# Linear-plus-local attention and two dense layers: three value products a head into one PSUM bank, x scaled as it leaves PSUM, phi's max and sum in one VectorE instruction

**Trace summary.** The page is one execution under the profiler, slowest core; times in us unless marked ns, Lnnn a source line. Parts: engine busy times, 40 slices in busy tenths (PEclk is TensorE's granted clock), DMA queues, the critical chain, the costliest instruction groups (busy, mean ns, idle before and its releaser), DMA issues.

```text
span 1031.4 us, 13984 instructions
## 1 busy us (share of the span) xinstructions
PE 1011.6 (98%) x5216; PEld 821.3 (80%) x5216; DVE 630.2 (61%) x1170; ACT 320.5 (31%) x744; POOL 170.0 (16%) x239
## 2 busy tenths in 40 slices
PE   5999999999999999999999999999999999999998
PEld 2766667777888888888998888888888888888897
DVE  3888888888664444434445566755655655565565
ACT  5999999995322111111212233001000100100000
POOL 5478777771000000000000000000000000000000
PEclk8999999999999999999999999999999999999999
DMA  5353443411320000000000232000000100100010
GB/s 184 120 154 112 145 144 133 134 55 53 119 86 21 1 1 1 0 0 0 1 1 1 62 94 88 23 1 5 37 0 0 41 0 0 41 0 0 0 42 21
DMA packets 22017, 49.49 MB, mean 48 GB/s; under 512 B 5184, under 2 KB 5328, under 8 KB 21968
## 3 DMA queue, kind: packets, MB, share of 16 engines
q1 hardware_dynamic: 21968, 48.85, 14.5%
HBM read 44.04 MB, written 4.79 MB: 47 GB/s over the span
## 4 chain that ended last, share of the span: by engine, by line
PE 86%; ACT 7%; DVE 5%; issue 1%; DMA 0%; POOL 0%; DVEq 0%; ACTq 0%
PE ps L588 38%; PE ps L602 19%; PE ps L610 19%; ACT prob L736 3%; PE ps L474 3%; DVE x_all L1037 2%; PE ps L513 2%; PE ps L544 1%; ACT x_low L742 1%; PE ps L519 1%; DVE pt_lo L1004 1%; DVE neg_max L990 1%; PE ps L477 1%; ACT phi_exp L784 1%; DVE x_all L1044 1%
## 5 line engine op out<-in xcount | busy, mean ns | idle before, releaser
L588 PE MATMUL ps<-x_hi,w 128*128 128x512 f32 (+1 forms) x1280 | 362.7, 368 | 0.0
L588 PEld LDWEIGHTS ps<-x_hi,w 128*128 128x128 f32 x1280 | 232.9, 189 | 40.9
L588 PE MATMUL ps<-x_lo,w 128*128 128x512 f32 (+1 forms) x640 | 235.4, 368 | 0.0
L602 PE MATMUL ps<-h_hi,w 128*128 128x512 f32 (+1 forms) x640 | 181.2, 368 | 0.0
L610 PE MATMUL ps<-w,h_hi 128*128 128x512 f32 x576 | 177.6, 390 | 0.0
L588 PEld LDWEIGHTS ps<-x_lo,w 128*128 128x128 f32 x640 | 120.5, 188 | 20.0
L602 PEld LDWEIGHTS ps<-h_hi,w 128*128 128x128 f32 x640 | 116.1, 189 | 20.0
L1081 DVE CAST h_hi<-act_tmp 128x512 fp32r<-128x512 f32 (+1 forms) x160 | 64.1, 400 | 110.3 <-PE ps L602 58.5
L831 ACT ACTIVATE act_tmp<-ps 128x512 f32<-128x512 f32 (+1 forms) x80 | 44.4, 555 | 276.0 <-PE ps L588 276.0
L610 PEld LDWEIGHTS ps<-w,h_hi 128*128 128x128 f32 x576 | 107.2, 188 | 21.4
L602 PE MATMUL ps<-h_lo,w 128*128 128x512 f32 (+1 forms) x320 | 117.7, 368 | 0.0
(11 more groups left out here) (120 smaller groups left out, 1167.6 us busy)
## 6 DMA issues: line engine op xcount, KB each, us to landing
nat<-nat_in SPq DMA_DIRECT2D x16, 768.0 KB, 4.3
qk<-qk_t SPq DMA_DIRECT2D x16, 608.0 KB, 4.2
stage<-w_in SPq DMA_DIRECT2D x32, 256.0 KB, 2.7
stage<-w_out SPq DMA_DIRECT2D x32, 256.0 KB, 3.0
out<-rows_out SPq DMA_DIRECT2D x18, 256.0 KB, 2.1
r_rows<-r_dram SPq DMA_DIRECT2D x32, 128.0 KB, 2.7
r_rows<-r_dram SPq DMA_DIRECT2D x32, 16.0 KB, 2.7
r_dram<-r_turned SPq DMA_DIRECT2D x16, 4.5 KB
```

The lines of the kernel that those rows point to most:

```text
L588: mm = pe.matmul(ps[:, bank:bank + width], w[:, n, wp, 0, cols], xp[:, m, 0:width], start=(m == 0 and part == 0), stop=(m == KM - 1 and pa ...
L602: mm = pe.matmul(ps[:, Y_AT + 512 * m:Y_AT + 512 * m + width], w[:, n, wp, 1, cols], hp[:, n % 2, 0:width], start=(n == 0 and part == 0), ...
```

**Starting point.**

- median of 3 runs: 1032.41 us (1032.32 to 1033.41)
- profiled execution: 1033.18 us, span 1031.4 us
- busy, whole span: PE 98%, DVE 61%, ACT 31%, POOL 16%
- busy in 160 to 180 us: PE 19.78, DVE 17.51, ACT 18.62, POOL 14.77 us of 20
- granted PE clock: 0.79 in 10 to 20 us, 0.85 in 20 to 40 us, 1.00 from 40 us on
- ScalarE, x_low L742 and L747, once a pair: 914 and 375 ns
- ScalarE, phi L791, once a pair: 738 ns
- VectorE, x_all L1037 and L1044, twice a pair: 617 and 284 ns each
- GpSimd, phi sum L424 and x times r_rows L390, once a pair: 1562 and 1427 ns
- gate instructions (L966 to L980) on the chain: 15.37 to 18.25 us

**Computes.**

```python
# B, H, S, D = 4, 8, 576, 64; all float32
scores = where(causal, -1e9, (q @ k.T) / 8)          # per head
a      = softmax(scores)
local  = a @ v
q_p    = where(q > 0, q, exp(q) - 1) + 1             # phi
mem    = (q_p @ M_prev) / (q_p @ z_prev + 1e-6)
g      = sigmoid(beta)                               # per head
x      = g * mem + (1 - g) * local                   # -> 2304 tokens x 512
x      = elu(x @ w_in)  @ w_out                      # 512 -> 2048 -> 512
x      = hardswish(x @ w_in2) @ w_out2
```

**Modification.** The value products become three matmuls a head (rounded v by `pt_hi`, low v by `pt_hi`, rounded v by `pt_lo`). The stationary tile holds the head's 64 columns beside 64 zero columns, so both heads add into one bank, each in its own half of the rows. The memory products take a block-diagonal M for both heads, also in three matmuls. VectorE multiplies that bank by `r_rows` as it writes x; `x_low`, the halves' sums and the GpSimd multiplication are gone. The factors R are turned earlier, and written to DRAM so that each head is one row. The ring has three banks in place of two. phi's max and sum are one VectorE instruction. At the start the first load is split, and beta's load and the gate instructions come earlier.

```diff
-RING = (G, Q0, C00, C01, C10, R, C11, C2, C3, PHI, TAIL)
+RING = (G, Q0, C00, R, C01, C10, C11, C2, C3, PHI, TAIL)
+RING_BANKS = (5, 4, 7)
+X_AT = 512 * 6
...
+    def v_tile(u, part, a, t):
+        return v_split[:, u, t, part].rearrange("p z d -> p (z d)")[:, D * a:D * a + P]
...
+            PRODUCTS = ((0, pt_hi), (1, pt_hi), (0, pt_lo))
+            MEMORY_PRODUCTS = ((0, phi_t_hi), (1, phi_t_hi), (0, phi_t_lo))
...
             def times_v(p, t):
                 for a in range(2):
-                    for part, pt in enumerate((pt_hi, pt_lo)):
-                        mm = pe.matmul(ps[:, x_at(a) + P * t - P:x_at(a) + S - P], v_tile(u, a, t), blocks(pt, a, t, P * t, S), start=False, stop=False)
+                    for part, pt in PRODUCTS:
+                        mm = pe.matmul(ps[:, X_AT + P * t - P:X_AT + S - P], v_tile(u, part, a, t), blocks(pt, a, t, P * t, S), start=False, stop=False)
...
             def times_m(p):
-                for part, ph in enumerate((phi_t_hi, phi_t_lo)):
-                    for a in range(2):
-                        d = slice(D * a, D * a + D)
-                        mm = pe.matmul(ps[:, x_at(a):x_at(a) + S - P], m_tile(u, a)[d], ph[d, P:S], start=False, stop=(part == 1))
+                for x, (part, ph) in enumerate(MEMORY_PRODUCTS):
+                    mm = pe.matmul(ps[:, X_AT:X_AT + S - P], m_split[:, u, part], ph[:, P:S], start=False, stop=(x == 2))
...
-            def low_rows(p):
-                act.activation(x_low[D:P, :, P:S], heads[:, :, 0:S - P], ACT.Copy).then_inc(x_low_done, 1)
-            def low_first(p):
-                act.activation(x_low[D:P, :, 0:P], ps[D:P, at:at + 2 * P].rearrange("p (a q) -> p a q", a=2), ACT.Copy).then_inc(q0_low_done, 1)
...
-            def positive_q(p):
-                act.activation(phi[:, u], q, ACT.Relu).then_inc(phi_line_done, 1)
...
+            def phi_sum(p):
+                dve.scalar_tensor_tensor(out=phi[:, u], in0=q, scalar=0.0, in1=phi_exp[:, :, :], op0=ALU.max, op1=ALU.add).then_inc(phi_done, 1)
...
             def sum_x(p):
-                dve.wait_ge(x_low_done, p + 1)
-                for a in range(2):
-                    add = dve.tensor_tensor(x_all[D * a:D * a + D, at + P:at + S], ps[0:D, x_at(a):x_at(a) + S - P], x_low[D:P, a, P:S], ALU.add)
+                dve.wait_ge(memory_done, p + 1)
+                dve.wait_ge(r_loaded[u], 32 * (p // 2 + 1))
+                dve.tensor_tensor(x_all[:, at + P:at + S], ps[:, X_AT:X_AT + S - P], r_rows[:, u, P:S], ALU.mult).then_inc(x_summed, 1)
...
+            gates()
             for g in range(2, PAIRS + 2):
...
+                if is_pair(g - 2):
+                    phi_sum(g - 2)
...
-                if g == 2:
-                    gates()
```

More of the change, by code:

```diff
@@ L38 @@
 Q0 = 10
-RING = (G, Q0, C00, C01, C10, R, C11, C2, C3, PHI, TAIL)
-LAST_BANKS = {C00: 5, C01: 0, C10: 1, C11: 2, C2: 3, C3: 4, R: 3, PHI: 5, TAIL: 2}
-LAST_BEFORE = {C00: G, C3: Q0, R: C2, PHI: C00, TAIL: C11, Q0: C3}
+RING = (G, Q0, C00, R, C01, C10, C11, C2, C3, PHI, TAIL)
+RING_BANKS = (5, 4, 7)
+X_AT = 512 * 6
+LAST_BANKS = {C00: 5, R: 7, C01: 0, C10: 1, C11: 2, C2: 3, C3: 4, PHI: 5, TAIL: 7}
+LAST_BEFORE = {C00: G, R: TAIL, C3: Q0, PHI: C00, TAIL: R, Q0: C3}
 CHUNK = 512
@@ L128, in build @@
     phi = sb("phi", [2, QT, P])
-    v_split = sb("v_split", [2, QT, 2, 2, D], F32R)
-    m_split = sb("m_split", [2, 2, 2, D], F32R)
-    x_low = sb("x_low", [2, S])
+    v_split = sb("v_split", [2, QT, 2, 3, D], F32R)
+    m_split = sb("m_split", [2, 2, P], F32R)
     pt_hi = sb("pt_hi", [2 * PT_HEAD], F32R)
@@ L176, in ring_at @@
             return 512 * LAST_BANKS[C3]
-        return 512 * (4 + (len(RING) * p + RING.index(c)) % 2)
-    def x_at(a):
-        return 512 * (6 + a)
+        return 512 * RING_BANKS[(len(RING) * p + RING.index(c)) % len(RING_BANKS)]
     def x_all_at(p):
@@ L197, in build @@
     zeros_ready = semaphore("zeros_ready")
+    v_zeros = semaphore("v_zeros")
     masks_step = semaphore("masks_step")
@@ L203, in build @@
     q_scaled = semaphore("q_scaled")
+    first_loaded = semaphore("first_loaded")
+    first_scaled = semaphore("first_scaled")
     scored = [semaphore(f"scored{i}") for i in range(QT)]
@@ L214, in build @@
     q0_done = semaphore("q0_done")
-    x_low_done = semaphore("x_low_done")
-    q0_low_done = semaphore("q0_low_done")
     x_summed = semaphore("x_summed")
     q0_summed = semaphore("q0_summed")
-    x_stored = semaphore("x_stored")
     phi_exp_done = semaphore("phi_exp_done")
     q_negated = semaphore("q_negated")
-    phi_line_done = semaphore("phi_line_done")
     phi_done = semaphore("phi_done")
@@ L252, in v_raw, with v_heads @@
         return nat[:, u, 0:QT * P].rearrange("p (t a d) -> p t a d", t=QT, a=2)
[L254 to L258, removed]
+    def v_tile(u, part, a, t):
+        return v_split[:, u, t, part].rearrange("p z d -> p (z d)")[:, D * a:D * a + P]
+    def v_heads(u, part):
+        return v_split[:, u, :, part, 0:3:2]
     def rows_of(buf, i, a):
@@ L295, in spread_r @@
                 if p >= 2:
-                    sp.wait_ge(r_loaded[p % 2], 64 * (p // 2))
+                    sp.wait_ge(r_loaded[p % 2], 32 * (p // 2))
                 sp.wait_ge(rounded[R], p + 1)
-                sp.dma_start(r_dram[p % 2], r_turned[0:2 * FULL + 1, :]).then_inc(r_sent, 16)
-                sp.wait_ge(r_sent, 16 * (p + 1))
+                heads = r_dram[p % 2, :, 0:EDGE].rearrange("a (i q) -> a i q", i=FULL)
+                sp.dma_start(heads, r_turned[0:2 * FULL, :]).then_inc(r_sent, 16)
+                sp.dma_start(r_dram[p % 2, :, EDGE:S], r_turned[2 * FULL:2 * FULL + 1, :]).then_inc(r_sent, 16)
+                sp.wait_ge(r_sent, 32 * (p + 1))
                 if p >= 2:
-                    sp.wait_ge(x_stored, p - 1)
+                    sp.wait_ge(x_summed, p - 1)
+                    sp.wait_ge(q0_summed, p - 1)
                 for a in range(2):
[L303 to L308, removed]
+                    sp.dma_start(r_rows[D * a:D * a + D, p % 2, :], r_dram[p % 2, a:a + 1, :].to_broadcast([D, S])).then_inc(r_loaded[p % 2], 16)
+            sp.dma_start(qk[:, 0, EDGE:QCOLS + S], qk_t[0, :, EDGE:QCOLS + S]).then_inc(first_loaded, 16)
+            sp.dma_start(qk[:, 0, 0:EDGE], qk_t[0, :, 0:EDGE]).then_inc(qk_loaded[0], 16)
             load_nat(0)
-            sp.dma_start(beta_sb[:, :], beta.to_broadcast([P, H])).then_inc(beta_loaded, 16)
             load_qk(1)
@@ L372, in round_vm @@
                     pool.wait_ge(q0_done, p - 1)
-                m_raw = nat[:, u, 2 * QT * P + P:NAT].rearrange("p (a d) -> p a d", a=2)
-                pool.tensor_scalar(m_split[:, u, :, 0], m_raw, 1.0, 1.0, ALU.mult, ALU.mult).then_inc(vm_rounded, 1)
-                pool.tensor_copy(v_split[:, u, :, :, 0], v_raw(u)).then_inc(vm_rounded, 1)
+                if p == 0:
+                    pool.wait_ge(v_zeros, 1)
+                m_raw = nat[:, u, 2 * QT * P + P:NAT]
+                pool.tensor_scalar(m_split[:, u, 0], m_raw, 1.0, 1.0, ALU.mult, ALU.mult).then_inc(vm_rounded, 1)
+                pool.tensor_copy(v_heads(u, 0), v_raw(u)).then_inc(vm_rounded, 1)
             def low_vm(p):
                 u = p % 2
-                m_raw = nat[:, u, 2 * QT * P + P:NAT].rearrange("p (a d) -> p a d", a=2)
+                m_raw = nat[:, u, 2 * QT * P + P:NAT]
                 pool.wait_ge(vm_rounded, 2 * p + 2)
[L381 to L390, removed]
+                pool.tensor_tensor(m_split[:, u, 1], m_raw, m_split.bitcast(F32)[:, u, 0], ALU.subtract)
+                pool.tensor_tensor(v_heads(u, 1), v_raw(u), v_split.bitcast(F32)[:, u, :, 0, 0:3:2], ALU.subtract).then_inc(vm_split, 1)
             def phi_by_z(p):
@@ L418, in scale_phi @@
                 pool.tensor_tensor(ph, ph, f_nat[:, u, :].rearrange("p (x o) -> p x o", o=1).to_broadcast([P, 2 * QT, D]), ALU.mult).then_inc(phi_scaled, 1)
[L420 to L426, removed]
+            pool.memset(v_split.bitcast(F32)[:, :, :, :, 1], 0.0).then_inc(v_zeros, 1)
             pool.memset(prob[:, :, P_ALL - D:P_ALL], 0.0).then_inc(zeros_ready, 1)
+            pool.wait_ge(first_loaded, 16)
+            pool.tensor_scalar(qk[:, 0, EDGE:QCOLS], qk[:, 0, EDGE:QCOLS], -0.125, 1.0, ALU.mult, ALU.mult).then_inc(first_scaled, 1)
+            pool.wait_ge(qk_loaded[0], 16)
+            pool.tensor_scalar(qk[:, 0, 0:EDGE], qk[:, 0, 0:EDGE], -0.125, 1.0, ALU.mult, ALU.mult).then_inc(q_scaled, 1)
             for g in range(1, PAIRS + 2):
@@ L430, in _ @@
                     scale_q(g - 1)
-                if is_pair(g - 2):
-                    phi_sum(g - 2)
                 if is_pair(g - 3):
                     scale_phi(g - 3)
-                if is_pair(g - 4):
-                    store_x(g - 4)
                 if g in (8, 10, 12):
@@ L442, in _ @@
                     phi_by_z(g - 2)
-                if is_pair(g - 1):
-                    round_vm(g - 1)
                 if is_pair(g - 2):
```

(108 more changed lines are left out.)

**Forecast.** TensorE was taken to bound the pair loop, with about 13.7 us of its own work a pair. Added products, freed waits, start and last pair: 1032.4 + 27 - 5 - 4 - 1.5 = 1049 us, range 1040 to 1055.

**Effect.** Run time went up by 1.6%.

The changed kernel takes 1048.95 us (median of 4 runs, 1047.26 to 1049.68) against 1032.5 us before: a ratio of 1.0158, 95% interval 1.0146 to 1.0170, so 16.5 us slower. The profiled execution after took 1047.26 us, 14.1 us more than the profiled one of before. It was the shortest of the four and had the highest mean granted clock of TensorE (0.998, against 0.997 in the one of 1048.52 us and 0.995 in the other two).

The account below looks back on a forecast made before the run.

Parts of the forecast that it names:

- The rival: Pair loop: TensorE's packed records hide waits for ScalarE, so relieving it by 2.0 us a pair gives near 1023 us; faster 0.06.
- The added product: Value products in the pair loop: a third matmul adds about 0.89 us a head, 1.78 us a pair, on TensorE.
- The memory products: Pair loop: three full matmuls in turn replace 64-row ones side by side; about level, 0.1 us counted back.
- The waits that are freed: Pair loop: lighter ScalarE and the third ring bank free only waits, about 0.5 us in some ten pairs, 5 us.
- VectorE about even: Pair loop: VectorE about breaks even, two halves merged in each sum against the phi instruction taken from GpSimd.
- The start: Kernel start: gate instructions, which held the chain for 2.9 us, leave it; with the split first load, 4 us saved.
- The last pair: End of the pair loop: path through ScalarE's copy and two sums shorter by 1 to 2 us.

**Why the prediction was right, and which of its terms were off.**

The forecast was slower, 1049 us, because the added matmuls meet an engine that is already full; measured were 1048.95 us. The main cause is the third value product. With that product left out of the changed kernel the time is 1028.5 us, 20.4 us less and below the 1032.5 us of the kernel before; with that product alone added to the kernel before it is 1052.5 us, 20.3 us more. The rival, that TensorE's closely packed records hide waits for ScalarE and so the relief of ScalarE would win (1023 us), is refuted as a forecast of the time: ScalarE's share of the chain fell from 7% to 0% and its busy time by 30 us, yet a pair takes 15.07 us in place of 13.97 us. Its premise was partly so: there were hidden waits, but they were worth less than the added work.

That the total was met to the microsecond is luck: terms of it missed in opposite directions, and one step, VectorE's, failed.

- **The added product.** Reckoned from the matmul steps as 1.78 us a pair (the steps as listed add up to 0.88 us a head, 1.76 us a pair). The timeline of the kernel with that product alone shows 1.75 us a pair, 28 us over sixteen. Right.
- **The memory products.** Put at 0.1 us a pair saved. Comparing two kernels in which the trace shows no gap on TensorE, with the same number of value products (the kernel before with the third product added, against the changed kernel with phi made as before), the group gives 0.3 us: the four transposes ahead of the memory products take 0.36 us in place of 0.53, the memory products 0.69 in place of 0.61, the first-row value products behind them 0.62 in place of 0.72, and the first-row memory products 0.34 in place of 0.45. Undersized by 0.2 us a pair, 3 us.
- **The waits that are freed.** Put at 0.5 us in ten pairs, 5 us, and given to the third bank and the lighter engines. Measured: 13.97 + 1.75 - 0.30 would be 15.42 us a pair, and the changed kernel without its new wait (phi made as before) takes 14.58 us, so 0.83 us a pair, 12.5 us over fifteen. This is the term that was mis-sized most, and most of it came another way. With the product alone added, two ring banks and ScalarE's and GpSimd's work as before, a pair grew by 1.25 us and not by 1.75 us: 0.50 us a pair, 7.5 us, are waits that the added work itself covers. The rest of the change, phi's place apart, frees 0.33 us a pair, 5 us, the size of the forecast. The third bank alone, taken away again from the changed kernel, costs 0.35 us a pair and 5.4 us in all. The forecast counted only gaps that the trace prints, and so took 13.7 us a pair as TensorE's own work; 14.58 - 1.75 + 0.30 leaves 13.1 us. One of the waits not printed is found in seven transposes in a row, 1.10 us with two ring banks and 0.86 us with three, with no gap shown in either.
- **VectorE about even.** Its busy time is nearly even (630 us before, 625 us after), but the step failed: the order of its instructions was not read. The new phi instruction, 0.93 us on average in 40 to 240 us, stands ahead of the split that the second head's value products wait for. Moved behind two splits, with the same instructions on every engine, the kernel takes 1041.45 us; where it stands it costs 7.5 us. The Trainium skill says it in general, in "PSUM — Partial Sum Buffer", section "Engine vs sequencer instructions": the queues of ScalarE, VectorE and GpSimd are strictly first in, first out. The traces agree: with phi ahead the split starts 1.0 us after phi's start, when phi has ended, and TensorE waits 0.43 us.
- **The start.** Put at 4 us. In the profiled execution the first pair's memory products come 2.6 us earlier in spite of 1.75 us of added value products, so about 4.3 us, the right size by another route and partly by luck. The gate instructions did leave the chain, but the split first load was no gain (5.03 us on the chain in place of 3.50 us, and the first scores start at 6.30 us in place of 5.20 us). TensorE reached the first pair's first block 3.2 us earlier (17.14 us in place of 20.38 us), 2.2 us of it by the third bank, but then sat idle for 1.53 us until GpSimd had made the row factors, so the next pair's scores began only 1.8 us earlier (19.45 in place of 21.28 us). The granted clock was 1.00 in 20 to 30 us where it was 0.69 before. That part varies: with the same start and phi placed later the clock there was 0.86 and the memory products came at 33.3 us, not 32.3 us.
- **The last pair.** Put at 1 to 2 us. From the last memory products to the end nothing was gained: 787 us in both.

Sum of the measured terms: 28.0 - 4.8 - 12.5 - 4.3 + 7.2 = 13.6 us, with 0.48 us a pair over fifteen for phi's place; the two profiled executions are 14.1 us apart. The medians are 16.5 us apart, because the profiled execution of the changed kernel was 1.7 us below its median and that of before 0.7 us above; a shorter gain at the start in most executions would fit, which was not shown. The too small figure for the waits and the overlooked order, 7.5 and 7 us, cancelled. How much of the 0.33 us a pair is the third bank's and how much the lighter ScalarE's, GpSimd's or the earlier turn of the row factors stays open; the bank's 0.35 us, measured with phi in its early place, leaves no clear share for them.

TensorE's busy share was no guide here: 98% before and after, and in 60 to 200 us it was 139.96 us of 140 in the kernel before with the added product and 140.00 us in the changed one with phi later, though the first takes 15.22 us for a pair and the second 14.59 us. The Trainium skill advises against it in "Perfetto Trace Analysis", section "Identifying the Most-Contended Engine", and names instead MFU (arithmetic done as a share of the peak rate) and the busy share of the weight loads. The traces agree for the weight loads: in the same stretch they were busy for 105.07 us in the first of the two kernels and 110.92 us in the second.

**What to carry to other kernels.**

Where one engine is full, price a change by the steps of the work it adds to that engine, and only then ask what the relief of the others frees; here the whole of the reordering, the third bank and 2 us a pair taken off ScalarE bought less than the 1.75 us put on TensorE cost. The added work itself covers some of the old waits (0.5 of its 1.75 us a pair). When an instruction moves to another engine, check its place in that engine's order (here the same instruction cost 7.5 us in one place and nothing measurable in another): name the first instruction behind it that a full engine waits for. Count waits by comparing the steps of equal groups of instructions with and without the dependency, not by the gaps printed, and when several terms are uncertain, check each by itself even if the total fits.

**What the hardware showed that was not expected.**

- Matmuls with 64 rows of stationary operand (64*128 in the rows) cost their full-height neighbours time. The kernel before with the third product added, then the changed kernel with phi made as before:

```profile
156.20 0.60 PE L505 MATMUL ps<-ident,prob 128*128 128x128 f32 x4
156.73 0.47 PE L562 MATMUL ps<-phi_t_hi,m_split 64*128 64x448 f32 x2
157.04 0.37 PE L562 MATMUL ps<-phi_t_lo,m_split 64*128 64x448 f32 x2
157.34 0.44 PE L570 MATMUL ps<-pt_hi,v_split 128*128 128x128 f32 x2
```

```profile
163.88 0.60 PE L508 MATMUL ps<-ident,prob 128*128 128x128 f32 x4
164.24 0.66 PE L562 MATMUL ps<-phi_t_hi,m_split 128*128 128x448 f32 x2
164.73 0.36 PE L562 MATMUL ps<-phi_t_lo,m_split 128*128 128x448 f32 x1
164.93 0.33 PE L570 MATMUL ps<-pt_hi,v_split 128*128 128x128 f32 x2
```

Four transposes took 0.53 us when a 64-row matmul followed and 0.36 us when a full-height one did, and the full-height group behind the 64-row ones was 0.10 us slower (0.72 against 0.62 us). Two 64-row matmuls of 448 columns ran side by side in 0.31 us where full-height ones step by 0.20 us. So the four 64-row memory products won 0.08 us against three full-height ones (0.61 against 0.69 us), and their neighbours lost 0.27 us. The Trainium skill, in "TensorE: Matmul & The Clock Gate", section "Part 3: Packing small matmuls — row/col tiling", describes matmuls in different row groups as overlapping. The traces agree on the overlap, and show a cost at its borders.
- VectorE's phi instruction, the same work each time, took 0.81 to 1.09 us (0.93 us on average in 40 to 240 us) ahead of the splits, and 0.81 to 0.83 us in the kernel that has it two splits later. Why was not tried.
